# Gram products in four 64x64 quarters of the array, with queries in front of keys in the buffer

**Profiler page.** The page is one execution under the profiler, slowest core; times in us unless marked ns, Lnnn a source line. Parts: engine busy times, 40 slices in busy tenths (PEclk is TensorE's granted clock), DMA queues, the critical chain, the costliest instruction groups (busy, mean ns, idle before and its releaser), DMA issues.

```text
span 1096.8 us, 24215 instructions
## 1 busy us (share of the span) xinstructions
PE 1048.2 (96%) x10096; PEld 847.0 (77%) x10096; DVE 670.8 (61%) x1580; ACT 445.8 (41%) x662; POOL 74.7 (7%) x38
## 2 busy tenths in 40 slices
PE   7188999999999999999999999999999999999998
PEld 5176677788788888778888778888868888888887
DVE  7856699544678744568735559844468754444433
ACT  4323664543354532355442345342335352223332
POOL 4011100342000010000010000010000000000000
PEclk9699999999999999999999999999999999999999
DMA  7006576765866644856544756554666564476673
GB/s 231 0 4 189 173 254 226 233 189 171 242 173 173 188 117 117 247 152 194 168 137 117 204 173 194 167 158 117 133 200 189 156 189 118 117 220 197 191 196 104
DMA packets 79564, 184.23 MB, mean 168 GB/s; under 512 B 9056, under 2 KB 26464, under 8 KB 79456
## 3 DMA queue, kind: packets, MB, share of 16 engines
q1 hardware_dynamic: 79456, 182.68, 57.9%
HBM read 152.76 MB, written 29.88 MB: 167 GB/s over the span
## 4 chain that ended last, share of the span: by engine, by line
PE 87%; DVE 8%; ACT 3%; issue 2%; DMA 0%; POOL 0%; ACTq 0%; SPq 0%; DVEq 0%
PE y_ps L1053 34%; PE h_ps L1037 34%; PE slot L892 3%; PE slot L997 3%; PE slot L957 2%; PE slot L977 2%; PE slot L1007 2%; PE slot L945 1%; PE slot L969 1%; ACT lanes L543 1%; DVE lanes L726 1%; PE y_ps L880 1%; DVE inv_lane L732 1%; DVE g_sb L799 1%; DVE gq L689 1%
## 5 line engine op out<-in xcount | busy, mean ns | idle before, releaser
L1037 PE MATMUL h_ps<-x_hi,w_hl 128*128 128x512 f32 x1152 | 362.7, 398 | 7.0 <-DVE w_hl L786 4.1
L1053 PE MATMUL y_ps<-g_hi,w_hl 128*128 128x512 f32 x1152 | 367.2, 400 | 0.0
L1037 PEld LDWEIGHTS h_ps<-x_hi,w_hl 128*128 128x128 f32 x1152 | 212.6, 189 | 61.6 <-issue 8.3
L1053 PEld LDWEIGHTS y_ps<-g_hi,w_hl 128*128 128x128 f32 x1152 | 211.4, 188 | 53.0 <-issue 6.0
L603 ACT CAST g_hi<-g_sb 128x512 fp32r<-128x512 f32 x192 | 119.2, 621 | 286.5 <-DVE g_sb L799 150.3
L1053 PE MATMUL y_ps<-g_lo,w_hl 128*128 128x512 f32 x576 | 226.1, 392 | 0.0
L1037 PE MATMUL h_ps<-x_lo,w_hl 128*128 128x512 f32 x576 | 223.4, 395 | 0.0
L813 DVE TENSOR_TENSOR g_lo<-g_sb,g_hi 128x512 fp32r<-128x512 f32 x192 | 132.8, 691 | 85.9 <-ACT g_hi L603 85.4
L1053 PEld LDWEIGHTS y_ps<-g_lo,w_hl 128*128 128x128 f32 x576 | 108.5, 188 | 24.4
L1037 PEld LDWEIGHTS h_ps<-x_lo,w_hl 128*128 128x128 f32 x576 | 108.6, 189 | 23.5
L804 DVE TENSOR_TENSOR g_sb<-h_ps,e_sb 128x512 f32<-128x512 f32 x96 | 66.2, 690 | 90.1 <-ACT e_sb L598 88.6
(11 more groups left out here) (100 smaller groups left out, 891.6 us busy)
## 6 DMA issues: line engine op xcount, KB each, us to landing
w_hl<-w_parts SPq DMA_DIRECT2D x320, 384.0 KB, 3.2
w_parts<-w_hl SPq DMA_DIRECT2D x32, 768.0 KB, 4.4
w_raw<-w_in SPq DMA_DIRECT2D x32, 192.0 KB, 4.4
w_raw<-w_out SPq DMA_DIRECT2D x32, 192.0 KB, 4.5
k_sb<-k_tok SPq DMA_DIRECT2D x6, 768.0 KB, 6.0
kq_t<-q_t SPq DMA_DIRECT2D x12, 384.0 KB, 6.6
v_sb<-v_tok SPq DMA_DIRECT2D x6, 768.0 KB, 7.8
y_out<-out_sb SPq DMA_DIRECT2D x18, 256.0 KB, 3.8
```

What stands on the lines that cost most here:

```text
L1037: last = nc.tensor.matmul(h_ps[s % 2][:], w_hl[:, 0, ring, w, c * P:(c + 1) * P], x[:, m, c, :], start=(c, n) == order[0], stop=(c, n) == ...
L1053: last = nc.tensor.matmul(y_ps[c][:], w_hl[:, 1, ring, w, cols], g[:, g_buffer(s), :], start=f == 0 and n == 0, stop=f == FC - 1 and n == 2)
```

**Starting point.**

| | before |
|---|---|
| time, median of 3 | 1099.8 us |
| profiled execution: time / span | 1098.51 us / 1096.8 us |
| mean granted TensorE clock | 0.986 |
| TensorE busy | 1048.2 us (96%) |
| weight loads busy | 847.0 us (77%) |
| VectorE busy | 670.8 us (61%) |
| ScalarE busy | 445.8 us (41%) |
| chain that ended last, by engine | PE 87%; DVE 8%; ACT 3%; issue 2% |
| of it the Grams (PE slot L892) | 3% |
| L892 MATMUL slot<-kq_t 64*128 64x256 | x320, median 376 ns |
| L689 masking, gq<-slot,mask 128x512 | x80, mean 685 ns |

**Computes.**

```python
B, H, S, D = q.shape                      # 4, 8, 768, 48
k_n = k / (np.linalg.norm(k, axis=-1, keepdims=True) + 1e-06)
state = np.zeros((B, H, D, D))
for t in range(S):
    kt, vt, bt = k_n[:, :, t], v[:, :, t], beta[:, :, t, None]
    y[:, :, t] = np.einsum('bhd,bhde->bhe', q[:, :, t], state)
    v_old = np.einsum('bhde,bhd->bhe', state, kt)
    state = state + bt[:, :, :, None] * np.einsum('bhd,bhe->bhde', kt, vt - v_old)
x = y.transpose(0, 2, 1, 3).reshape(B * S, H * D)     # 3072 x 384
h = x @ moe_w_in                                      # 384 -> 2048
x = np.where(h > 0, h, np.exp(np.minimum(h, 0)) - 1) @ moe_w_out
h = x @ moe2_w_in
return (h / (1 + np.exp(-1.702 * h))) @ moe2_w_out
```

**Change tried.** The queries move to place 0 of the buffer `kq_t` and of `gq`, the keys to place 1, with the masks and all readers following. `gram_pair` cuts each product of 128 keys by 256 columns into two: the first 64 keys by columns 0 to 191 (all queries and the first 64 keys), the last 64 keys by columns 64 to 255 (the last 64 queries and all keys). The columns left out are zero by the mask. With the two heads of a pair this makes four products, each in its own 64x64 quarter of the array. `first_gram` keeps its form. The rest of the diff exchanges index 0 and 1 in the readers (`resid`, `couple`, `sweep`, `yT`, `source`, `clear`).

```diff
-  sp.dma_start(kq_t[HALF * half:HALF * half + D, :, 1, :], q_t[it, half, :, :, :])
+  sp.dma_start(kq_t[HALF * half:HALF * half + D, :, 0, :], q_t[it, half, :, :, :])
...
   # gram_pair
   for a in range(2):
       p = i + a
-      for half in range(2):
-          rows = slice(HALF * half, HALF * half + HALF)
-          last = nc.tensor.matmul(banks[half][:, a * 2 * P:(a + 1) * 2 * P], kq_t[rows, p, 0, :],
-                                  kq_t[rows, p, :, :].rearrange("p a t -> p (a t)"), start=True, stop=True)
-          if a == 1:
+      for part, half in ((0, 0), (1, 1), (1, 0), (0, 1)):
+          rows, out = slice(HALF * half, HALF * half + HALF), slice(HALF * part, HALF * part + HALF)
+          cols = slice(HALF * part, HALF * part + 2 * P - HALF)
+          last = nc.tensor.matmul(banks[half][out, a * 2 * P + cols.start:a * 2 * P + cols.stop],
+                                  kq_t[rows, p, 1, out],
+                                  kq_t[rows, p, :, :].rearrange("p a t -> p (a t)")[:, cols],
+                                  start=True, stop=True)
+          if a == 1 and part != half:
               last.then_inc(slot_filled, 1)
...
   # first_gram
-  last = nc.tensor.matmul(banks[half][:, a * P:(a + 1) * P], kq_t[rows, p, 0, :], kq_t[rows, p, q, :], ...)
+  last = nc.tensor.matmul(banks[half][:, a * P:(a + 1) * P], kq_t[rows, p, 1, :], kq_t[rows, p, q, :], ...)
```

More of the change, by code:

```diff
@@ L404, in load_attention @@
                 for half in range(2):
-                    sp.dma_start(kq_t[HALF * half:HALF * half + D, :, 1, :], q_t[it, half, :, :, :]).then_inc(q_in, 16)
+                    sp.dma_start(kq_t[HALF * half:HALF * half + D, :, 0, :], q_t[it, half, :, :, :]).then_inc(q_in, 16)
                 sp.dma_start(beta_sb[:], beta_tok[it, :, :]).then_inc(beta_in, 16)
@@ L488, in _ @@
             nc.gpsimd.affine_select(out=mask[:, 0, :], in_=mask[:, 0, :], compare_op=ALU.is_gt, fill=0.0, base=0,
+                                    pattern=[[1, P]], channel_multiplier=-1).then_inc(consts_pool, 1)
+            nc.gpsimd.affine_select(out=mask[:, 1, :], in_=mask[:, 1, :], compare_op=ALU.is_gt, fill=0.0, base=0,
                                     pattern=[[-1, P]], channel_multiplier=1).then_inc(consts_pool, 1)
-            nc.gpsimd.affine_select(out=mask[:, 1, :], in_=mask[:, 1, :], compare_op=ALU.is_gt, fill=0.0, base=0,
-                                    pattern=[[1, P]], channel_multiplier=-1).then_inc(consts_pool, 1)
             nc.gpsimd.memset(kq_t[:], 0.0).then_inc(consts_pool, 1)
@@ L530, in attention @@
                     ps = filled(act, "kT", i, it)
-                    nc.scalar.copy(kq_t[:, 4 * i:4 * i + 4, 0, :],
+                    nc.scalar.copy(kq_t[:, 4 * i:4 * i + 4, 1, :],
                                    ps[:].rearrange("p (a t) -> p a t", t=P)).then_inc(slot_read_act, 1)
@@ L542, in attention @@
                         emptied(act, "gramK", FIRST_SOURCES[part] // 4 - 1, it)
-                    nc.scalar.mul(g_src[rows, :, heads], gq[rows, heads, 0, rows].rearrange("p h i -> p i h"),
+                    nc.scalar.mul(g_src[rows, :, heads], gq[rows, heads, 1, rows].rearrange("p h i -> p i h"),
                                   -1.0).then_inc(g_src_ready, 1)
@@ L548, in attention @@
                     act.wait_ge(g_src_ready, sources_before(it + 1))
-                    nc.scalar.copy(gq[rows, :, 0, rows],
+                    nc.scalar.copy(gq[rows, :, 1, rows],
                                    zero[rows, :].unsqueeze(2).to_broadcast([SUB, HEADS, SUB])).then_inc(diag_cleared, 1)
@@ L560, in attention @@
                     ps = filled(act, "couple", i, it)
-                    nc.scalar.copy(gq[0:P - SUB, 4 * i:4 * i + 4, 0, SUB:],
+                    nc.scalar.copy(gq[0:P - SUB, 4 * i:4 * i + 4, 1, SUB:],
                                    ps[0:P - SUB, :].rearrange("p (h t) -> p h t", t=P)[:, :, SUB:]).then_inc(slot_read_act, 1)
@@ L679, in attention @@
                 if stage in ("gramK", "gramQ"):
-                    ps, q = filled(dve, stage, i, it), int(stage == "gramQ")
+                    ps, q = filled(dve, stage, i, it), int(stage == "gramK")
                     nc.vector.tensor_tensor(
@@ L898, in first_gram @@
             def first_gram(stage, i):
-                q = int(stage == "gramQ")
+                q = int(stage == "gramK")
                 if (stage, i) == ("gramQ", 0):
@@ L907, in first_gram @@
                         rows = slice(HALF * half, HALF * half + HALF)
-                        last = nc.tensor.matmul(banks[half][:, a * P:(a + 1) * P], kq_t[rows, p, 0, :],
+                        last = nc.tensor.matmul(banks[half][:, a * P:(a + 1) * P], kq_t[rows, p, 1, :],
                                                 kq_t[rows, p, q, :], start=True, stop=True)
@@ L944, in attention @@
                         p = PAIRS_B * i + a
-                        last = nc.tensor.matmul(ps[:, a * 2 * D:(a + 1) * 2 * D], kq_t[:, p, 0, :], state[:, p, :],
+                        last = nc.tensor.matmul(ps[:, a * 2 * D:(a + 1) * 2 * D], kq_t[:, p, 1, :], state[:, p, :],
                                                 start=True, stop=True)
@@ L956, in attention @@
                             rows = slice(SUB * quad, SUB * quad + SUB)
-                            last = nc.tensor.matmul(ps[rows, a * P + SUB:(a + 1) * P], gq[:, 4 * i + a, 0, rows],
+                            last = nc.tensor.matmul(ps[rows, a * P + SUB:(a + 1) * P], gq[:, 4 * i + a, 1, rows],
                                                     tinv_t[:, 4 * i + a, SUB:], start=True, stop=True)
@@ L976, in attention @@
                             rows, h = slice(SUB * r, SUB * r + SUB), b * H + a
-                            last = nc.tensor.matmul(ps[rows, a * D:(a + 1) * D], gq[0:P - SUB, h, 0, rows],
+                            last = nc.tensor.matmul(ps[rows, a * D:(a + 1) * D], gq[0:P - SUB, h, 1, rows],
                                                     u_sb[0:P - SUB, h, 0:D], start=True, stop=True)
@@ L995, in attention @@
                                            u_pair[:, p, D:D + SUB])[operand]
-                                rhs = kq_t[:, p, 1, :] if operand == 0 else gq[:, h, 1, :]
+                                rhs = kq_t[:, p, 0, :] if operand == 0 else gq[:, h, 0, :]
                                 last = nc.tensor.matmul(out, lhs, rhs, start=operand == (0 if it else 1),
```

**Effect.** Faster: a run takes 0.69% less time than it did.

The changed kernel took 1091.87 us (median of 4 runs, 1090.32 to 1093.3) against 1099.65 us before (median of 4). The ratio is 0.9931, with a 95% interval of 0.9916 to 0.9946: 7.8 us faster.

What follows compares the result with a forecast made beforehand. The prediction took TensorE to set the pace where the change acts. Saving 8.5 us over 40 groups, less 1 to 2 us of waiting for VectorE, left 7 us: 1092.8 us, range 1089.0 to 1101.0.

Steps and rivals of the forecast that it cites:

- the four quarters would stream together: In a Gram group on TensorE: four quarters run at once, so a group streams for 4 x 0.16 = 0.64 us.
- its strongest rival: Gram groups: quarters go only two at a time, 1.28 us streaming, kernel about 1117 us; chance of slower 0.20.
- 0.21 us a group by the columns: Gram groups on TensorE: streaming falls from 0.85 to 0.64 us, 8.5 us in all over 40 groups.
- a little more: Head of a Gram group: weights half as wide may save slightly more; no size given.
- 1 to 2 us of new waiting for VectorE: Fourth Gram group waits for masking: 0.2 to 0.4 us of earlier gain lost, 1 to 2 us over five blocks.
- 7 us to the end: Whole kernel: the part of the 8.5 us saving expected to reach the end, giving 1092.8 us.

**Why the prediction held, and where its sizes were off.**

**The main cause.** A group of Grams (what one call of `gram_pair` issues, from its start to that of the next product) streams fewer columns through TensorE, 192 for 256, and TensorE sets the pace there. With the 64 columns dropped and the array still in halves, which leaves out products that are needed, a group fell from 1.07 to 0.85 us and the kernel took 1092.28 us; with the array in quarters and all columns kept, a group took 1.02 us and the kernel 1097.95 us, against 1098.8 us for the kernel before on that chip. Both together give 0.81 us a group, 1091.87 us against 1099.65 on the first chip and 1090.82 us, in another order, on the second. So 0.21 to 0.22 us of the 0.26 are the columns, and 0.04 to 0.05 the narrower quarter. The quarters are what lets the columns be dropped with the whole mask still covered, since each half of the keys leaves out another 64 columns.

**Four quarters at once.** The forecast assumed, by another stage where four column tiles ran at once, that the four quarters would stream together; its strongest rival had them two at a time, 1.28 us a group and about 1117 us. The assumption held: the sixteen instructions of a group start in four sets of four, the four of a set within 0.02 us, and the last three sets 0.16 us apart, which is what one instruction of 192 columns alone takes. With 16 x 0.16 = 2.56 us of streaming in 0.81 us, more than three ran at once on average. Issuing quarters of the same rows next to each other changed nothing: 0.81 us a group and 1090.82 us. The Trainium skill, "TensorE: Matmul & The Clock Gate", Part 3 on packing small matmuls, states that products on different tiles of the array run concurrently, and its table has splits by rows and columns at once; this trace agrees, with sixteen instructions in 0.81 us.

**The size of the step.** The forecast was 0.21 us a group by the columns, 8.5 us over 40 groups, with "a little more" for narrower weights. It measured 0.26 us, 10.4 us in all, the little more being 0.04 to 0.05 us. The trace has it at the head of a group, where the forecast put it: the second set starts 0.05 us later than streaming alone would have it (0.21 for 0.16 us), where before it was 0.10 us (0.32 for 0.215). With quarters and all columns it was 0.05 as well, with halves and 192 columns 0.10, and a load of quarter-array weights took 133 ns where one of half-array weights took 186 ns.

**What did not arrive.** Forecast were 1 to 2 us of new waiting for VectorE. Measured are 8 x 0.26 = 2.08 us a block saved on TensorE and a block only 1.67 us shorter, so 0.41 us a block or 2 us in all are lost, at the upper end of the forecast. Most of it is one place. The fourth group of a block needs banks that are masked, and so free again, only after the second group's end, behind a run of activation and masking of 4.46 us before and 4.45 us after; the third group lies beside that run, and its saving becomes waiting (0.28 us before, 0.55 after; over the five blocks 1.3 and 2.7 us). With masking cut to half, which leaves out the queries' Grams, the wait vanished, the third group to the fourth fell from 3.01 to 2.40 us, and the kernel took 1086.85 us, against 1090.82 on that chip with all of it masked. The Trainium skill, "TensorEngine Tiling (Array Packing)", section "PSUM Bottleneck", says that tiling speeds up TensorE but not the emptying of PSUM, where these banks lie; this trace agrees in that one place of a block, with 0.55 us of waiting.

**The sum.** Forecast were 7 us to the end, 1092.8 us. Five blocks at 1.67 us make 8.35, and the medians show 7.8: the mechanism held, and a saving sized 1.9 us too low was partly offset by a loss at the upper end of its range. The profiled execution alone shows 5.2 us (spans of 1096.8 and 1091.6), because there the Grams of the first woven block began 3.0 us later; from there to the end it has 988.4 us for 996.6, 8.2 us less. In the stretch before them, ahead of all quartered products, the granted clock was 0.69 and 0.63 between 80 and 90 us, against 0.78 and 1.00 before. Runs of the changed kernel lie at 1090.3 to 1090.6 and at 1093.1 to 1093.3 us; that the clock of the first block parts them fits the trace, but the faster ones have no trace. With the quarters in another order, on the second chip, the traced execution began these Grams at 101.1 us, 2.1 us sooner, took 988.3 us from there, and its span was 2.2 us shorter.

**What to carry to other kernels.**

If a triangular mask throws part of a product away, cut the stationary operand so that each piece can leave out its own dead columns, order the moving operand so that what is left is one contiguous run, and place the pieces in different quarters of the array; the gain here was by columns streamed (0.21 to 0.22 of 0.26 us a group), while the split as such gave little. Count the gain from start to start of neighbouring products, and then look at the chain for groups that lie beside a run of other engines: what those save turns into waiting. Where two profiled executions are compared, compare the period of a steady block too, since a stretch ahead of it can shift: here by 3.0 us, against an effect of 7.8.

**What the runs showed of the hardware that was not expected.**

Twice as many product instructions, with twice as many weight loads, cost nothing: sixteen quarter-array instructions of 192 columns took 0.81 us and eight on halves of the array 0.85 us. A load of 64 by 64 weights took 133 ns (median), one of 64 by 128 took 186 to 187 ns.

The granted clock of the lightly loaded first block differed from one execution to the next at the same products: over 55 to 60 us it read 1.00 before and 0.70, 0.79, 0.90, 0.76 and 0.74 in the changed kernel and in those with the other order, all columns, halves of the array and half of the masking; the first Grams beside the layers began at 100.2 us before and between 100.9 and 103.2 us in the others. The mean of 0.70 lies between the two levels of 1.2 GHz (0.50) and 2.4 GHz (1.00). TensorE stood idle from 30 to 50 us in the kernel before and after, and the clock read 0.50 in the last fifteen of them.
